# Early attention pairs overlapped with each other, later weight splits, and other token blocks in the second half

**Profiler page.** One profiled execution on the slowest core, in us unless ns is written; L12 is line 12 of the kernel. 1 busy time (PEld: TensorE's weight loads), 2 busy tenths in 40 slices (PEclk: granted clock), 3 DMA queues, 4 the chain that ended last, 5 costly groups with the idle time before them and its releaser, 6 DMA issues.

```text
span 1520.4 us, 20752 instructions
## 1 busy us (share of the span) xinstructions
PE 1503.0 (99%) x7564; PEld 1238.9 (81%) x7564; DVE 910.5 (60%) x1351; ACT 443.3 (29%) x816; POOL 270.0 (18%) x290
## 2 busy tenths in 40 slices
PE   7999999999999999999999999999999999999999
PEld 6677778787777777777788888888889888888887
DVE  5777888887878888878752233433533525525423
ACT  4322322322323223223222223322222323223221
POOL 5867044152310110200000020001002020020000
PEclk9999999999999999999999999999999999999999
DMA  8754343345232423331111021464375456547532
GB/s 242 224 146 144 93 149 127 109 133 149 92 109 60 132 71 112 105 104 59 40 36 56 0 84 49 168 230 178 135 290 200 186 209 238 212 150 276 217 126 100
DMA packets 101533, 210.57 MB, mean 138 GB/s; under 512 B 45152, under 2 KB 49248, under 8 KB 101472
## 3 DMA queue, kind: packets, MB, share of 16 engines
q1 hardware_dynamic: 93024, 176.18, 34.3%
q0 software_dynamic: 8448, 33.56, 6.5%
HBM read 161.48 MB, written 48.23 MB: 138 GB/s over the span
## 4 chain that ended last, share of the span: by engine, by line
PE 91%; DVE 5%; issue 2%; ACT 1%; DMA 0%; POOL 0%; SPq 0%; DVEq 0%; ACTq 0%
PE ps L606 49%; PE ps L759 23%; PE ps L780 13%; PE ps L662 2%; PE ps L634 2%; DVE att L1125 1%; PE ps L621 1%; DVE att L1087 1%; DVE ps L1156 1%; ACT fr L862 1%; DVE ps L1097 1%; DVE att L1089 1%; DMA io<-in_moe_w_out 0%; PE ps L647 0%; DVE att L1074 0%
## 5 line engine op out<-in xcount | busy, mean ns | idle before, releaser
L606 PE MATMUL ps<-fr 128*128 128x512 f32 x3648 | 863.2, 394 | 1.7 <-DVE fr L1165 0.9
L606 PEld LDWEIGHTS ps<-fr 128*128 128x128 f32 x3648 | 676.9, 188 | 158.6 <-issue 13.7
L759 PE MATMUL ps<-fr 128*128 128x448 f32 (+1 forms) x1680 | 353.2, 370 | 1.7 <-issue 1.5
L759 PEld LDWEIGHTS ps<-fr 128*128 128x128 f32 x1680 | 315.1, 188 | 37.2 <-issue 3.1
L780 PE MATMUL ps<-fr 128*128 128x512 f32 x864 | 199.4, 389 | 0.0
L780 PEld LDWEIGHTS ps<-fr 128*128 128x128 f32 x864 | 162.2, 188 | 33.2
L1156 DVE TENSOR_TENSOR ps<-g,ps 128x512 f32<-128x512 f32 x144 | 99.8, 693 | 133.7 <-ACT g L862 132.2
L862 ACT ACTIVATE att<-ps 128x448 f32<-128x448 f32 (+3 forms) x222 | 98.9, 462 | 256.9 <-PE ps L759 133.0
L862 ACT ACTIVATE g<-ps 128x512 f32<-128x512 f32 x152 | 90.7, 596 | 280.3 <-PE ps L606 280.3
L862 ACT ACTIVATE fr<-ps 128x512 fp32r<-128x512 f32 (+1 forms) x168 | 97.3, 586 | 189.3 <-DVE ps L1156 176.4
L1151 DVE TENSOR_TENSOR fr<-ps,fr 128x512 fp32r<-128x512 f32 x144 | 99.4, 690 | 85.6 <-ACT fr L862 85.6
(11 more groups left out here) (70 smaller groups left out, 847.3 us busy)
## 6 DMA issues: line engine op xcount, KB each, us to landing
fr<-w_w_sums_scratch SPq DMA_DIRECT2D x80, 896.0 KB, 6.1
fr<-w_w_out_split_scratch SPq DMA_DIRECT2D x40, 512.0 KB, 8.5
w_w_sums_scratch<-fr POOLq DMA_DIRECT2D x16, 896.0 KB, 4.1
att<-in_k SPq DMA_DIRECT2D x32, 288.0 KB
att<-in_q SPq DMA_DIRECT2D x64, 144.0 KB, 3.7
att<-in_v SPq DMA_DIRECT2D x32, 288.0 KB
y_scratch<-io SPq DMA_DIRECT2D x36, 256.0 KB, 2.2
io<-x_scratch SPq DMA_DIRECT2D x8, 1024.0 KB, 5.4
```

Of the source, the lines that this page charges most:

```text
L606: last = pe.matmul(dst, s_, m_, start=start and j == 0 and e == 0, stop=stop and j == len(terms) - 1 and e == 2)
L759: done = pe.matmul(dst, st, mv, start=i < 3 and j == 0 and e == 0, stop=j == 1 and e == 2, skip_group_check=True)
```

**Old kernel.**

- time, median of 3: 1519.81 us (1519.68 to 1520.23)
- the profiled execution: time / span: 1522.09 / 1520.4 us
- busy: PE / PEld / DVE / ACT / POOL: 1503.0 / 1238.9 / 910.5 / 443.3 / 270.0 us
- chain that ended last: PE / DVE / issue: 91% / 5% / 2%
- products of `high_low` (L606): 3648
- products of `block` (L759) / of `rows` (L780): 1680 / 864
- granted TensorE clock in every stretch: 1.00

**Computes.**

```python
# attention: q, k, v are (8, 8, 576, 64); k and v are averaged over 8 neighbours (72 keys)
scores = scale * q @ k_p.T ; attn = softmax(scores) ; x = attn @ v_p      # x: 4608 x 512
# first feed-forward part: w_in 512 x 2048, w_out 2048 x 512
h = x @ w_in ; g = max(0.01 * h, h) ; y = g @ w_out
# second part: w1, w2 512 x 1024, w3 1024 x 1024, w_out2 1024 x 512
out = ((y @ w1) * (y @ w2)) @ w3 @ w_out2
```

**Modification.** In the prologue, keys and values have DMA semaphores of their own; the next pair's keys and queries are turned (`qk`) before this pair's `pv`; probabilities are normalized and turned one head at a time; turned probabilities and PV use banks 2 and 3, folds banks 0 and 1 alone; the PSUM copies of queries and probabilities are all on ScalarE. GpSimd begins its weight splits once the third pair's keys are pooled. In the second half the token blocks are 512, 512, 512, 384, 384 in place of 512, 448, 448, 448, 448; the folded matrix is loaded in two parts, after the first and second group; three row blocks in place of two are begun before their last quarter.

```diff
-    BLOCKS = [NT] + [448] * 4
+    BLOCKS = [NT] * 3 + [384] * 2
-    GAPS = (1, 4, 4, 1, 1, 2)
+    GAPS = (2, 4, 2, 1, 2, 2)
+        THIRD = 2
...
-                    [("split", 2), ("split", 3)], *some(2), [("normalize", 0)], *some(2),
-                    [("early_turn", 0, 0)], *some(2), [("early_turn", 0, 1)], *some(2),
-                    [("pv", 0)], *some(2)]
-            for n in range(1, EARLY):
-                for what, gap in zip((("qk", n), ("scores", n), ("normalize", n), ("early_turn", n, 0),
-                                      ("early_turn", n, 1), ("pv", n)), GAPS):
-                    plan += [[what], *some(gap)]
+                    [("split", 2), ("split", 3)]]
+            for n in range(EARLY):
+                early = n + 1 < EARLY
+                plan += [[("normalize", n)], *some(GAPS[0]), [("pool_keys", n + 1) if early else ("pool_values", n)]]
+                plan += [*some(GAPS[1] if n else GAPS[1] - 2), [("early_turn", n, 0)]]
+                plan += [*some(GAPS[2]), [("pool_values", n) if early else ("pool_keys", n + 1), ("early_turn", n, 1)]]
+                if early:
+                    plan += [*some(GAPS[3]), [("qk", n + 1)]]
+                plan += [*some(GAPS[4]), [("pv", n)]]
+                if n + 1 < EARLY:
+                    plan += [*some(GAPS[5]), [("scores", n + 1)]]
...
             pool.wait_ge(wo2_ready, 8)
+            pool.wait_ge(keys_pooled, 3)
             load1(0, 0)
...
-                        if f == 0:
-                            if 2 * pair + half > 0:
-                                sp.wait_ge(rows_done, rows_before(2 * pair + half))
-                            load_wf(half)
+                        if f == 0 and 2 * pair + half > 0:
+                            sp.wait_ge(rows_done, rows_before(2 * pair + half))
+                        if f < 2:
+                            load_wf(half, (2 * f, 2 * f + 1))
...
-                    last = pe.transpose(ps[0:SP, SECOND + u // UB, (u % UB) * ROWS:(u % UB + 1) * ROWS],
+                    last = pe.transpose(ps[0:SP, THIRD + u // UB, (u % UB) * ROWS:(u % UB + 1) * ROWS],
...
-                    if w >= 4:
-                        pe.wait_ge(fold_copied, w - 3)
+                    if w >= 2:
+                        pe.wait_ge(fold_copied, w - 1)
...
-                                ps[:, w % 4, :], part == 0, part == FOLDS - 1)
+                                ps[:, w % 2, :], part == 0, part == FOLDS - 1)
...
                     rows(half, 1, range(3))
+                    rows(half, 2, range(3))
                     for i in range(c):
-                        rows(half, i, [3] if i < 2 else range(4))
+                        rows(half, i, [3] if i < 3 else range(4))
...
                 act.wait_ge(qk_turned, n + 1)
+                if isinstance(n, int) and n < EARLY:
+                    copy(q_t[:, HS:S], ps[:, SECOND + 1, 0:HS])
...
-                copy(probs_t[0:SP, h, 0:HS], ps[0:SP, SECOND, 0:HS]).then_inc(early_act, 1)
+                copy(probs_t[0:SP, h, 0:HS], ps[0:SP, THIRD, 0:HS])
+                copy(probs_t[0:SP, h, HS:S], ps[0:SP, THIRD + 1, 0:HS]).then_inc(early_act, 1)
...
                 if what == "normalize":
-                    normalize(n)
+                    for h in range(2):
+                        dve.wait_ge(exp_done, 2 * n + h + 1)
+                        normalize(n, 6 * n + 3 * h, slice(h, h + 1))
```

More of the change, by code:

```diff
@@ L172, in build @@
         first_queries = sem("first_queries")
-        qkv_in = sem("qkv_in")
+        keys_in = sem("keys_in")
+        values_in = sem("values_in")
         keys_pooled = sem("keys_pooled")
@@ L186, in build @@
         early_act = sem("early_act")
-        early_dve = sem("early_dve")
         probs_turned = sem("probs_turned")
@@ L252, in start_plan @@
                 for part in range(FOLDS):
-                    turn = part == (6 if w == 0 else 1) and w + 1 < F2 // P
+                    turn = part == (6 if w == 0 else 0) and w + 1 < F2 // P
                     parts += [[("turn", w + 1)] * turn + [("fold", w, part)]]
@@ L446, in load_early, with load_heads @@
                                  ).then_inc(arrived, DMA)
[L448 to L452, removed]
+            def load_heads(src, buf, b, i, arrived):
+                sp.dma_start(buf[:, :, :], src[bass.ds(b, 1), :, 2 * i:2 * i + 2, :]
+                             .rearrange("b p h n -> p (b h) n")).then_inc(arrived, DMA)
             def load_queries(b, i, arrived):
@@ L458, in load_queries, with load_next_keys, load_next_values, load_next_pair @@
                                  ).then_inc(arrived, DMA)
-            def load_next_pair(n, b, i):
+            def load_next_keys(n, b, i):
                 sp.wait_ge(qk_turned, n + 1)
                 sp.wait_ge(keys_pooled, n + 1)
+                load_heads(k_v, raw_k, b, i, keys_in)
+                load_queries(b, i, keys_in)
+            def load_next_values(n, b, i):
                 sp.wait_ge(values_pooled, n + 1)
-                load_pair(b, i)
+                load_heads(v_v, raw_v, b, i, values_in)
+            def load_next_pair(n, b, i):
+                load_next_keys(n, b, i)
+                load_next_values(n, b, i)
             def store_rest(n):
@@ L495, in _ @@
             sp.sem_inc(io_stored, BASE)
-            sp.dma_start(raw_k[:, :, :], k_v[0:1, :, 0:2, :].rearrange("b p h n -> p (b h) n")).then_inc(first_keys, DMA)
+            load_heads(k_v, raw_k, 0, 0, first_keys)
             load_queries(0, 0, first_queries)
@@ L500, in _ @@
                 load_early("w_out2", n)
[L501 to L504, removed]
+            load_heads(v_v, raw_v, 0, 0, values_in)
             for what, n, *more in start_plan():
@@ L511, in _ @@
                     load_early("w3", n + 2)
-                if what == "scores":
-                    load_next_pair(n, (n + 1) // PAIRS, (n + 1) % PAIRS)
+                if what == "qk":
+                    load_next_keys(n, (n + 1) // PAIRS, (n + 1) % PAIRS)
+                if what == "early_turn" and more[0] == 0:
+                    load_next_values(n, (n + 1) // PAIRS, (n + 1) % PAIRS)
                 if what == "pv":
@@ L553, in load_ring, with load_wf @@
                              ).then_inc(ring_in[n % RING], DMA)
-            def load_wf(half):
-                for f in range(4):
+            def load_wf(half, fs):
+                for f in fs:
                     sp.dma_start(wf[:, f].bitcast(F32), wfs_dram[half % 2 * 4 + f]).then_inc(wf_in, DMA)
@@ L610, in qk @@
             def qk(n):
-                if isinstance(n, int) and n == 0:
+                early = isinstance(n, int) and n < EARLY
+                if early and n == 0:
                     pe.wait_ge(first_queries, 2 * DMA)
                 else:
-                    pe.wait_ge(qkv_in, 4 * DMA * (n + 1))
+                    pe.wait_ge(keys_in, 3 * DMA * n)
                 pe.wait_ge(keys_pooled, n + 1)
-                if not (isinstance(n, int) and n == 0):
+                if early and n:
+                    pe.wait_ge(probs_ready, 2 * n)
+                if not early:
                     pe.wait_ge(x_act, n)
@@ L639, in early_turn @@
             def early_turn(n, h):
-                pe.wait_ge(probs_ready, n + 1)
+                pe.wait_ge(probs_ready, 2 * n + h + 1)
+                if h == 0 and n:
+                    pe.wait_ge(x_act, n)
+                    pe.wait_ge(x_dve, n)
                 if h == 1:
                     pe.wait_ge(early_act, 2 * n + 1)
-                    pe.wait_ge(early_dve, 2 * n + 1)
                 for u in range(U):
-                    last = pe.transpose(ps[0:SP, SECOND + u // UB, (u % UB) * ROWS:(u % UB + 1) * ROWS],
+                    last = pe.transpose(ps[0:SP, THIRD + u // UB, (u % UB) * ROWS:(u % UB + 1) * ROWS],
                                         probs[:, h, u, 0:SP], ident[0:ROWS, 0:ROWS])
@@ L655, in pv @@
                     pe.wait_ge(early_act, 2 * n + 2)
-                    pe.wait_ge(early_dve, 2 * n + 2)
                 else:
@@ L661, in pv @@
                     for h in range(2):
-                        last = pe.matmul(ps[h * D:(h + 1) * D, SECOND + half, 0:HS], v_sum[:, h, :],
+                        last = pe.matmul(ps[h * D:(h + 1) * D, (THIRD if early else SECOND) + half, 0:HS], v_sum[:, h, :],
                                          probs_t[0:SP, h, half * HS:(half + 1) * HS], start=True, stop=True)
@@ L872, in exp @@
                     act.wait_ge(shifted, 2 * n + h + 1)
-                    last = act.activation(powers[:, h], probs[:, h, :, 0:SP], ACT.Exp)
-                last.then_inc(exp_done, 1)
+                    act.activation(powers[:, h], probs[:, h, :, 0:SP], ACT.Exp).then_inc(exp_done, 1)
             def early_copy(n, h):
                 act.wait_ge(early_turned, 2 * n + h + 1)
-                copy(probs_t[0:SP, h, 0:HS], ps[0:SP, SECOND, 0:HS]).then_inc(early_act, 1)
```

(74 more changed lines are left out.)

**Predicted.** The prediction took TensorE, busy for 99% of the span, to bound both places. With 4 us less over the prologue and the second half's sum unchanged, it forecast 1516.0 us, range 1509 to 1523 us.

**Outcome.** Run time stayed within half a per cent, up by 0.13%.

With the change the kernel takes 1522.01 us (median of 22, 1519.04 to 1526.28), beside it the kernel before 1520.44 us (22, 1519.35 to 1523.2): ratio 1.0013, 95% interval 1.0007 to 1.0018. It became 1.6 us slower where 4 us less were forecast. The profiled execution spans 1520.0 us, 0.4 us less than the one before, so its rows show where time moved, and only the repeated times show how much was lost.

What follows compares the result with a forecast made beforehand.

Steps and rivals of the forecast that it cites:

- TensorE bounds both: Prologue and second half: TensorE, busy for 99% of the span, sets the pace in both places the change acts.
- stays as it was: Second half: 1680 block products keep their columns; at 202.6 ns (448), about 227 (512), 178 (384) their sum is unchanged.
- The way to the other side: Second half: load is a floor, 672 products lose 17 ns each, 11 us, ending about 1527 us; slower by over 0.2%: 0.16.
- key turns at 83 ns each: Prologue: six key turns with loads of their own took 0.50 us, so loads overlap and 188 ns is probably no floor.
- 4 us less over the prologue: Prologue: earlier key turns and normalizing one head at a time bring a pair from about 16 to 15 us.
- no new wait from GpSimd's later splits: Main stage: a step (24 products, 5.4 us) asks for a slot no faster than GpSimd makes one.

Runs made afterwards that it cites:

- the first four runs: On one chip: second half alone and prologue alone against the kernel before, the change without later folded-matrix loads, the change again; kernel before 1520.09 us.

**Why the prediction was wrong.**

**The main cause.** The change ended 1.6 us above the kernel before (ratio 1.0013) because in the halves of 384 tokens the weights for the fourth group landed too late: there the DMA engines, and not TensorE alone, set the pace. The second half of the change put alone into the kernel before took 1521.94 us against 1520.09 us; the prologue alone took 1520.12 us. With the folded matrix's loads of the later blocks left out, so that later rows are multiplied by the half still in the buffer, the change fell to 1514.08 us, the gap before the fourth group went in all four such halves, and the DMA share of that stretch fell from 0.97 to 0.75.

**"TensorE bounds both" is the step that failed.** The forecast costed the block sizes by columns only. But each group streams its weights once, 2 x 896 KB, whatever the number of columns. A group is 42 products: 9.5 us at 512 columns, 8.5 us at 448, 7.3 us at 384. With the two 512 KB loads that follow in the first two groups that is 2.88 MB, or 303 GB/s at 512 columns and 395 GB/s at 384, in a kernel whose DMA rate in these halves peaks at 422 to 434 GB/s in slices of 0.8 us. The Trainium skill, "DMA: Bandwidth & Descriptors", section Specifications, gives a fabric ceiling of 435 GB/s; these peaks agree, though single slices in other traces reach 443 to 452 GB/s. The peak is not held: from the first of these loads (1336.04 us) to the end of the wait (1349.89 us) the engines moved 4.8 of the 5.8 MB asked for, 345 GB/s. The fourth group's first block comes 72 products after the first of these loads goes out, and 30 after the second pair: 12.5 and 5.2 us at 384 columns, 16.3 and 6.8 us at 512.

**The sum of the second half, "stays as it was", was wrong in both directions.** The forecast put 384 columns on a straight line through 448 and 512, at 178 ns; they took 173.5 ns. By the length of halves that run without a wait (36.72 us of block products at 512 columns, 32.83 us at 448, 28.11 us at 384), before: 2 x 36.72 + 8 x 32.83 = 336.1 us; after: 6 x 36.72 + 4 x 28.11 = 332.8 us, 3.3 us less, because a product of 448 columns lay 2.6 ns above the line through 384 and 512. Waits for ring weights went the other way: before, the ten halves are 3.0 us longer in all than without waits; after, the four of 384 tokens are 6.8 us longer (119.27 us against 112.44 us), the six of 512 none. -3.3 + 6.8 - 3.0 = +0.5 us, which is what the second half of the profiled execution lost (551.1 us from the first block product to the last row product, against 550.6 us). That is less than the 1.9 us that the second half alone lost in repeated times, because the waits differ between executions: 7.9 us when the change was traced again, 7.5 us with the second half alone, 5.5 us on another chip, with the change and ScalarE's first two steps each waiting for its own fold store; and 2.3 us in place of 3.0 us when the old second half was traced again, behind the new prologue. From the first block product to the last row product the old blocks took 550.6 and 549.8 us, the new ones 551.1, 551.7 and 552.1 us, and 549.7 us on the other chip.

**The contention turns the sign of the change.** Without the folded matrix's later loads the kernel before took 0.9987 of its time and the change 0.996 of the same kernel's on its own chip. On that footing the change is about 0.27% faster, 4 us. In the traces of these two runs 3.0 us of it are the second half's, 544.5 against 547.5 us.

**The forecast slowdown did not come.** The way to the other side was that the weight load of 188 ns is a floor and 384 columns take 195 ns. They took 173.5 ns, so the loads overlap, as argued from key turns at 83 ns each. At 384 columns PEld is busy for 7.30 of 7.30 us while products go at 173.5 ns: a busy weight load row is no proof of a load-bound TensorE here. The Trainium skill, "Perfetto Trace Analysis", section Identifying the Most-Contended Engine, takes the share of LDWEIGHTS as a measure of nearness to the roofline; in this stretch it fits, as 160 of the 173.5 ns are columns at 2.4 GHz, but it could not show the wait that the DMA brought.

**"4 us less over the prologue" was mis-sized; the measured gain is 2.2 us at its end and about nothing in the time.** The forecast took a stretch in which VectorE and ScalarE stand on the chain (9.6 us) for time that TensorE partly loses. TensorE's own waits show the bound: past the start only 3.2 us for probabilities and 1.9 us of small ones were idle in the prologue before, as fold parts filled the rest, and 3.9 us were still idle after it. The first main product came 2.2 us earlier (88.54 against 90.70 us). Of that, 0.9 us went at the seam, where the first step waits for the last fold to be stored from the buffer that it writes: the store took 4.4 us in place of 2.0 us, behind loads for the later splits. In the one trace of the new prologue where these loads went out after the store, it took 2.5 us and there was no stall. With each step waiting for its own half of the buffer the stall went too, and the second step began at 95.48 us in place of 96.99 us.

Another 0.3 us went in the main stage: there TensorE waits six times for VectorE, 1.4 us in all in every trace with the new prologue and 0.9 us in every trace with the old; why is open. Part of the 2.2 us is chance: the first main product started at 90.70 and 89.81 us in two traces of the old prologue at full clock, and at 87.95 to 89.23 us in five of the new. The first block product started at 966.68 and 965.62 us with the old prologue and at 965.50, 965.75 and 966.63 us with the new one and its stall; so 0.2 us on average is what arrived, and the prologue alone took 0.9997 of the time before, interval 0.9988 to 1.0006.

**Half right:** the forecast expected no new wait from GpSimd's later splits, and TensorE waited for no slot in the main stage. But their loads moved too, to where the last fold is stored, and that the forecast left out.

**Open:** why 448 columns cost 16 ns beyond their streaming time and 384 and 512 about 13.4 ns; and why leaving out the loads gave the kernel before only 1.2 us when its two traces had 3.0 and 2.3 us of waits. No run tells the smaller blocks apart from the split of the folded matrix's loads into two parts, as both came in together. At 512 columns the split did no harm: the second half of 512 tokens took 36.72 us with it and 37.82 us before, with all four loads behind the first group. Whether another order of these loads keeps the blocks' gain at 384 columns was not tried.

**What to carry to other kernels.**

When a block is made smaller, divide what it must load, not only what it must compute, by its new duration: here the weights per group stayed at 1.83 MB while the group shrank from 8.5 to 7.3 us. Read it in the stretch where transfers pile up, not in the span's average (139 GB/s here says nothing of 366 GB/s before the wait). And what overlapping a prologue can win is bounded by the idle time of the bounding engine, not by the length of the other engines' chain.

**What was not expected of the hardware.**

At 2.4 GHz, 128 more columns cost 226.7 - 173.5 = 53.2 ns, their streaming time (128 / 2.4 = 53.3), and yet 448 columns, halfway, cost 202.7 ns and not 200.1 ns. That was worth 3.3 us over the 8 x 162 products of the eight halves.

Some executions of every kernel but two had a mean granted clock of 0.997 to 0.999, and most of these were 2 to 5 us longer: on the first four runs' chip the kernel before took 1519.96 us (median of 23) at 1.000 and 1520.29 to 1523.57 us (4) below it. One of the profiles caught such a stretch, in the prologue of the kernel before with the later loads left out (the granted clock is the third figure from the right):

```profile
40.00:41.20 1.20, 1.20 (x10) 0.84 (x9) 0.45 (x1) 0.44 (x2) 1.20 (x1) 1.00 0.93 331
41.20:48.00 6.80, 6.80 (x28) 4.52 (x27) 3.21 (x6) 2.27 (x6) 5.29 (x6) 0.51 0.41 143
```

For nearly 7 us TensorE ran at its lower level of 1.2 GHz. Shortly before, up to 39.71 us, it had waited 1.60 us for probabilities. The Trainium skill, "TensorE: Matmul & The Clock Gate", section HAM oscillation, describes a clock that falls in mid-kernel after TensorE waited for DMA data. This trace shows such a fall, but not that the pause caused it: in the trace of the kernel before the same pause, 1.63 us up to 40.57 us, was followed by no fall. With executions at a clock of 1.000 alone on that first chip, the order is the same: 1519.96 us before, 1520.12 us for the prologue alone, 1521.59 us for the second half alone, 1522.28 us for the change. Among the 22 executions of the result, the 12 of the change at 1.000 took 1521.34 us (median) and the 10 below it 1523.46 us.
